# A fused attention and mixture-of-experts kernel: order of work at the seam between its two layers

## Chip, cores and metric

One core of a Trainium2 chip runs the kernel. The time is that of the device for one execution, in microseconds (us); lower is better. TensorE (PE) multiplies, VectorE (DVE), ScalarE (ACT) and GpSimd (POOL) work elementwise, SyncE (SP) issues transfers. GpSimd can't read PSUM.

## What is computed

```python
kv = einsum('bhsd,bhse->bhde', softmax_over_s(k), v)       # b 4, h 8, s 576, d 64
x = einsum('bhsd,bhde->bhse', softmax_over_d(q), kv)       # as 2304 tokens x 512
x = (1 / (1 + exp(-(x @ w_gate))) * (x @ w_val)) @ w_out   # inner width 1536
logits = x @ w_gate2                                       # 8 experts
e, g = argmax(logits), softmax(logits)[e]
# each expert takes its first `capacity` (576) tokens, in order of the tokens
out[token] = g * (relu(x[token] @ w1[e]) @ w2[e])          # inner width 1024, 0 where dropped
```

## The kernel before

The first layer (attention and the dense gated product) goes in six tiles of 384 tokens. `tile` (L1187) runs over 12 chunks `f` of the inner width: a gate product (12 matmuls into `gate_ps`), the output product of chunk `f` - 2 (`output`, 9 matmuls into three `acc_ps` banks), and a value product (12 matmuls into `val_ps`). Every operand is split into a high and a low float32r part, so every product is three matmuls (hi hi, hi lo, lo hi). ScalarE applies the sigmoid and keeps `h_hi`, VectorE multiplies gate by value (L965), GpSimd makes `h_lo` (L553). `site(u, f, m)` lets each engine put in steps at place `m` of chunk `f` (0 after the gate, 1 after the output, 2 after the value): attention of a later tile, routing of the tile before, and in the last tile the first expert's weights and gather.

Routing of a tile: 24 logit sums on VectorE (L898), `choose` (L904), `rank_sums` on PE (L1159), `ranks` on VectorE (L915), which needs ScalarE's exponential (`logits_exp`, L699), then three scatters of `(token, weight)` into a slot table in DRAM by GpSimd (`scatter_slots`, L518). After the last tile `counts` on PE and `listed` on VectorE make the list of the other experts; `list_ready` tells of it.

The second layer takes one expert at a time, 576 slots in two halves of 288. The slot list is fetched from the table, six indirect gathers (`gather`, L526, three for each half) bring rows into `xr_buf`, `turn_rows` (L1206) transposes them: turn `k` is half `k // 4`, chunk `k % 4`, into one of the two banks `attn_ps` and `misc_ps`. `rows_high` (ScalarE, L725) and `rows_low` (VectorE, L977) split each into `xd_hi` and `xd_lo`; turn `k` waits for the remainder of turn `k` - 2. `hidden` runs 16 units of 12 matmuls into `gate_ps` and `val_ps` by turns (L1084 to L1086); `result` runs five chunks of rows (L1252 to L1254, the last L1259 to L1262) into two `acc_ps` banks, each waiting for `y_set` of the chunk two before.

The first expert is known early: it is the one of token 0, and its expert is taken once more in the loop if later tokens came to it. Its slots and rows are fetched during the last tile (`FIRST_GATHER`, chunk 8). After the last value product PE turns its rows in four pairs: turns 0 to 3, output 10, turns 4 to 7, output 11 (L1276 to L1282). Then come `hidden(0, True)`, `result(0, 0)` with the rank sums after its step 0 and the counts after its step 6 (L1284), and three more results. ScalarE copies all eight turns, then the last tile's rows (`rows_out`), then runs `first_hidden` (L731: a Relu into `h_act`, then `hid_hi`); GpSimd makes the low parts from `h_act` (L573 to L582), and after them scatters the last tile's slots.

The other experts run in a loop of each engine (`Fori`). PE: `result(i, 4)` with the next expert's turns 0 to 3 between its steps, `hidden(i + 1)` with turns 4 to 7, `result(i + 1, 0..3)`. GpSimd, in the loop, waits until the old rows are turned (L620), fetches two slot lists (`fetch_slots`, L589, L623), gathers, scatters results (L608) and fetches the places of the next (L595). SyncE loads the experts' weights: after `list_ready` the four pieces of `w1` of the second expert (L474 to L479), in the loop the `w2` pieces, then the next `w1` (L480 to L490). ScalarE splits a piece (L723) and VectorE makes its remainder (L975); ahead of the loop they do the second expert's `w1`: ScalarE's order is result 0, result 1, pieces 0 and 1, result 2, pieces 2 and 3, result 3 (L787 to L794).

The order of all this is written out by hand, and engines meet in semaphores alone.

Of the kernel before, what the change touches and what calls it, by code (L numbers as in the profile page):

```python
# [15 lines left out]
G = 96  # L16
# [3 lines left out]
def linear_attention_moe_moe(nc, q, k, v, w_gate, w_val, w_out, w_route, w1, w2, out, capacity):  # L20
# [32 lines left out]
    LAST = TILES - 1  # L53
    assert D == KC * P and 2 * DH == P and KC == PAIRS and J * G == S and GH * G == HALF and TILES * T == N
# [6 lines left out]
    with ExitStack() as ctx:  # L61
# [117 lines left out]
        spare = sb("spare", [1, 1], U32)  # L179
# [89 lines left out]
        FIRST_GATHER = (8, 0)  # L269
        FIRST_SPLITS = {(3, 2): ("w1", 0), (4, 2): ("w2", 0), (5, 2): ("w1", 1), (6, 2): ("w2", 1),  # L270
# [76 lines left out]
        def read_by(b):  # L347

            return (S * (b + 1) - 1) // T

# [4 lines left out]
        def _(sp):  # L355
# [89 lines left out]

            def fetch_first(e0):
                slots_src = slot_dram.rearrange("(c s g p) w -> c s p g w", s=2, g=GH, p=G)
                places_src = slot_dram.rearrange("(c r) w -> c r w", r=SLOTS)
                sp.wait_ge(scattered[0], 16 * TC * (LAST // 2 + 1))
                sp.wait_ge(scattered[1], 16 * TC * (LAST // 2))  # L450
                for s in range(2):
                    sp.dma_start(in_slots[:, GH * s:GH * (s + 1), :], slots_src[bass.ds(e0, 1), s].rearrange("o p g w -> (o p) g w")
                                 ).then_inc(first_fetched, 16)
# [40 lines left out]
        def _(pool):  # L494
# [91 lines left out]
            slots_src = slot_dram.rearrange("(c s g p) w -> c s p g w", s=2, g=GH, p=G)  # L586
            places_src = slot_dram.rearrange("(c r) w -> c r w", r=SLOTS)

            def fetch_slots(e):  # L589

                for s in range(2):
                    src = slots_src[bass.ds(e, 1), s].rearrange("o p g w -> (o p) g w")
                    pool.dma_start(in_slots[:, GH * s:GH * (s + 1), :], src).then_inc(slots_fetched[s], 16)
# [24 lines left out]
            with pool.Fori(0, n) as i:  # L618
# [3 lines left out]
                pool.wait_ge(filled, 16)  # L622
                fetch_slots(e)  # L623
# [12 lines left out]
            pool.tensor_tensor(spare[:, :], empty[0:1, 0:1], empty[0:1, 1:2], ALU.add)  # L636
# [7 lines left out]
        def _(act):  # L644
# [80 lines left out]
            def rows_high(t, k):  # L725

                s, c = k // KC, k % KC
                act.wait_ge(xd_turned, 16 * t + 2 * k + 2)
                act.activation(xd_hi[:, c, HALF * s:HALF * (s + 1)], turn_ps[k % 2][:, 0:HALF], ACT.Copy).then_inc(xd_hi_set, 1)

            def first_hidden():  # L731

                for k in range(UNITS):
                    s, f = k // FC2, k % FC2
                    act.wait_ge(h1_summed, k + 1)
                    if k >= 2:
                        act.wait_ge(h1_lo_set, k - 1)
                    act.activation(h_act[:, k % 2, 0:HALF], h1_ps[k % 2][:, 0:HALF], ACT.Relu).then_inc(h1_kept, 1)
                    act.wait_ge(h1_kept, k + 1)
                    act.activation(hid_hi[:, f, HALF * s:HALF * (s + 1)], h_act[:, k % 2, 0:HALF], ACT.Copy).then_inc(h1_hi_set, 1)  # L740
# [41 lines left out]

            act.wait_ge(out_summed, TC * FC * TILES)
            first_hidden()
# [23 lines left out]
        def _(dve):  # L808
# [168 lines left out]
            def rows_low(t, k):  # L977
# [3 lines left out]
                dve.tensor_tensor(xd_lo[:, c, cols], turn_ps[k % 2][:, 0:HALF], xd_hi[:, c, cols].bitcast(F32),  # L981
# [65 lines left out]
            for u in range(TILES):  # L1047
# [29 lines left out]
        def _(pe):  # L1077
# [100 lines left out]
            def site(u, f, m):  # L1178
# [27 lines left out]
            def turn_rows(t, k):  # L1206

                s, c = k // KC, k % KC
                ps = turn_ps[k % 2]
                if k >= 2:  # L1210
                    pe.wait_ge(xd_lo_set, TURNS * t + k - 1)
                if c == 0:
# [5 lines left out]
            def hidden(t, first=False):  # L1218

                for k in range(UNITS):  # L1220
                    s, f = k // FC2, k % FC2

                    if not first:
                        pe.wait_ge(h1_lo_set, UNITS * t + k - 1)
                    elif k >= 2:
                        pe.wait_ge(h1_kept, k - 1)
                    if s == 0 and f % 2 == 0:
                        pe.wait_ge(w1_lo_set, PIECES2 * t + f // 2 + 1)

                    def ready(c):  # L1230
                        if f == 0:
                            pe.wait_ge(xd_lo_set, TURNS * t + KC * s + c + 1)
                    slots = slice(HALF * s, HALF * (s + 1))
                    product(h1_ps[k % 2][:, 0:HALF], [(w1_cols(w1_hi, c, f), w1_cols(w1_lo, c, f), xd_hi[:, c, slots], xd_lo[:, c, slots])
                                                      for c in range(KC)], ready).then_inc(h1_summed, 1)
                    if not first and k < KC:
# [37 lines left out]
            for u in range(TILES):  # L1274
                tile(u)
                for c in range(KC):  # L1276
                    if u < LAST:
                        x_of(u + 1, c)
                    else:
                        turn_rows(0, 2 * c), turn_rows(0, 2 * c + 1)  # L1280
                    if c % 2:
                        output(u, FC - LAG + c // 2)  # L1282
# [36 lines left out]
```

## Time and profile before

| what | value |
|---|---|
| median of 3 runs | 763.17 us (762.61 to 764.96) |
| the profiled execution's own time | 764.7 us |
| its span in the profile | 763.1 us |
| PE busy | 725.1 us, 95% |
| VectorE, ScalarE, GpSimd busy | 381.3, 297.8, 268.1 us |
| HBM read, written | 49.32, 15.00 MB |

Times in the rows are microseconds from the span's start unless marked ns. In an order of time a row is: start, duration, engine, line, operation, what is written `<-` what is read, shape, count, and in brackets how long the engine had been idle and what ended that. PEld is PE's weight load. In the issues of transfers the last number is the median time in us from issue to landing. Ends of matmuls are modelled: they are pipelined, so a duration is longer than the distance to the next start.

### The profile page before, as it was taken

What the parts mean: (1) busy time and instruction counts of PE and PEld (TensorE: products, weight loads), DVE (VectorE), ACT (ScalarE), POOL (GpSimd) and SP (SyncE); (2) the same over time, 40 slices, a digit from 0 to 9 for tenths busy, and PEclk for the clock granted to TensorE, in tenths of its full rate; (3) what the DMA queues carried; (4) which work ended last, traced back from release to release, by engine and by line L of the source; (5) the groups of instructions that cost most, each with busy time, mean ns of one, the idle gap of its engine ahead of it and who ended that gap; (6) DMA issues with size and microseconds to landing.
All of it is one profiled execution on the core that took longest, in us unless ns stands there. A gap on an engine that the chain in (4) does not pass through costs nothing.

```text
span 763.1 us, 11443 instructions
## 1 busy us (share of the span) xinstructions
PE 725.1 (95%) x4292; PEld 655.2 (86%) x4292; DVE 381.3 (50%) x849; ACT 297.8 (39%) x511; POOL 268.1 (35%) x240
## 2 busy tenths in 40 slices
PE   1899999999999999999999999998997999999996
PEld 1698899999899988998999989997985997988984
DVE  7754533553485745674365328623952442433532
ACT  2675643113343464454421231433533333433432
POOL 4575741221332432332322122351554442241202
PEclk9999999999999999999999999999998999999999
DMA  9992199800111212111100011340105542351231
GB/s 213 267 292 49 43 124 156 230 2 1 42 46 49 48 33 56 47 49 31 43 0 1 1 42 56 110 118 2 42 1 154 192 130 99 117 172 72 100 124 48
DMA packets 87989, 64.94 MB, mean 85 GB/s; under 512 B 47364, under 2 KB 77576, under 8 KB 87816
## 3 DMA queue, kind: packets, MB, share of 16 engines
q1 hardware_dynamic: 83592, 54.85, 29.9%
q0 software_dynamic: 4352, 9.49, 4.0%
q8 instruction: 29, 0.48, 0.3%
q14 instruction: 16, 0.13, 0.1%
HBM read 49.32 MB, written 15.00 MB: 84 GB/s over the span
## 4 chain that ended last, share of the span: by engine, by line
PE 87%; DVE 4%; DMA 2%; issue 2%; ACT 2%; POOL 1%; SPq 0%; POOLq 0%; DVEq 0%; ACTq 0%
PE val_ps L1084 9%; PE val_ps L1086 9%; PE val_ps L1085 9%; PE gate_ps L1084 9%; PE gate_ps L1086 8%; PE gate_ps L1085 8%; PE acc_ps L1155 7%; PE acc_ps L1157 7%; PE acc_ps L1156 7%; PE acc_ps L1254 3%; PE acc_ps L1253 3%; PE acc_ps L1252 3%; PE attn_ps L1113 1%; PE misc_ps L1131 1%; DVE k_part L832 1%
## 5 line engine op out<-in xcount | busy, mean ns | idle before, releaser
L553 POOL TENSOR_TENSOR h_lo<-h_act,h_hi 128x384 fp32r<-128x384 f32 x72 | 82.5, 1146 | 259.1 <-ACT h_hi L713 259.1
L713 ACT ACTIVATE h_hi<-h_act 128x384 fp32r<-128x384 f32 x72 | 37.8, 525 | 230.0 <-DVE h_act L965 230.0
L965 DVE TENSOR_TENSOR h_act<-val_ps,h_act 128x384 f32<-128x384 f32 x72 | 40.0, 555 | 167.6 <-PE val_ps L1086 167.4
L898 DVE SCALAR_TENSOR_TENSOR product_buf<-row_buf,wr_all 128x512 bf16<-128x512 f32 x144 | 120.9, 881 | 0.6 <-ACT row_buf L685 0.5
L1084 PE MATMUL gate_ps<-x_hi,wg_hi 128*128 128x384 f32 x288 | 98.5, 342 | 0.5 <-ACT h_act L710 0.5
L1084 PE MATMUL val_ps<-x_hi,wv_hi 128*128 128x384 f32 x288 | 98.6, 342 | 0.0
L1086 PE MATMUL val_ps<-x_hi,wv_lo 128*128 128x384 f32 x288 | 96.8, 336 | 0.0
L1085 PE MATMUL val_ps<-x_lo,wv_hi 128*128 128x384 f32 x288 | 96.6, 335 | 0.0
L1086 PE MATMUL gate_ps<-x_hi,wg_lo 128*128 128x384 f32 x288 | 96.6, 335 | 0.0
L1085 PE MATMUL gate_ps<-x_lo,wg_hi 128*128 128x384 f32 x288 | 96.4, 335 | 0.0
L1155 PE MATMUL acc_ps<-wo_hi,h_hi 128*128 128x512 f32 x216 | 88.8, 411 | 0.0
L1157 PE MATMUL acc_ps<-wo_hi,h_lo 128*128 128x512 f32 x216 | 85.3, 395 | 0.0
L1156 PE MATMUL acc_ps<-wo_lo,h_hi 128*128 128x512 f32 x216 | 85.2, 394 | 0.0
L975 DVE TENSOR_TENSOR w_lo<-w_raw,w_hi 128x1024 fp32r<-128x1024 f32 x36 | 44.5, 1237 | 79.2 <-ACT w_hi L723 78.9
L1084 PEld LDWEIGHTS val_ps<-x_hi,wv_hi 128*128 128x128 f32 x288 | 54.1, 188 | 2.4
L1084 PEld LDWEIGHTS gate_ps<-x_hi,wg_hi 128*128 128x128 f32 x288 | 54.2, 188 | 2.1 <-issue 1.1
L1085 PEld LDWEIGHTS val_ps<-x_lo,wv_hi 128*128 128x128 f32 x288 | 54.1, 188 | 1.9
L1085 PEld LDWEIGHTS gate_ps<-x_lo,wg_hi 128*128 128x128 f32 x288 | 54.1, 188 | 0.4 <-issue 0.2
L1086 PEld LDWEIGHTS gate_ps<-x_hi,wg_lo 128*128 128x128 f32 x288 | 54.1, 188 | 0.0
L1086 PEld LDWEIGHTS val_ps<-x_hi,wv_lo 128*128 128x128 f32 x288 | 54.0, 188 | 0.0
L608 POOL DMA_INDIRECT out_rows<-y_row,out_slots x20 | 22.6, 1131 | 87.2 <-ACT y_row L759 50.9
L710 ACT ACTIVATE h_act<-gate_ps 128x384 f32<-128x384 f32 x72 | 35.4, 491 | 40.5 <-PE gate_ps L1086 40.2
(187 smaller groups left out, 1498.8 us busy)
## 6 DMA issues: line engine op xcount, KB each, us to landing
w_raw<-in_moe_w SPq DMA_DIRECT2D x36, 512.0 KB, 6.2
k_buf<-in_k SPq DMA_DIRECT2D x16, 288.0 KB, 3.2
q_buf<-in_q SPq DMA_DIRECT2D x32, 144.0 KB, 3.7
v_buf<-in_v SPq DMA_DIRECT2D x32, 144.0 KB, 3.6
moe_rows<-row_buf SPq DMA_DIRECT2D x18, 256.0 KB, 2.2
out_rows<-zeros SPq DMA_DIRECT2D x1, 4608.0 KB, 23.4
wg_raw<-in_moe_w_gate SPq DMA_DIRECT2D x6, 512.0 KB, 8.3
wv_raw<-in_moe_w_val SPq DMA_DIRECT2D x6, 512.0 KB, 7.0
```

Of the source, the lines that this page charges most:

```text
L553: pool.tensor_tensor(h_lo[:, s, :], h_act[:, s, :], h_hi[:, s, :].bitcast(F32), ALU.subtract).then_inc(h_lo_set, 1)
L710: act.activation(h_act[:, s, :], gate_ps[:, 0:T], ACT.Sigmoid).then_inc(gate_opened, 1)
L713: act.activation(h_hi[:, s, :], h_act[:, s, :], ACT.Copy).then_inc(h_hi_set, 1)
L898: dve.scalar_tensor_tensor(out=product_buf[:, x % 2, :], in0=row_buf[:, g, :], scalar=1.0, in1=wr_all[:, e, :], op0=ALU.mult, op1=ALU.mult ...
L965: dve.tensor_tensor(h_act[:, s, :], val_ps[:, 0:T], h_act[:, s, :], ALU.mult).then_inc(gated, 1)
L975: dve.tensor_tensor(lo, raw, hi.bitcast(F32), ALU.subtract).then_inc(w1_lo_set if kind == "w1" else w2_lo_set, 1)
L1084: pe.matmul(ps, whi, xhi, start=n == 0, stop=False)
L1085: pe.matmul(ps, whi, xlo, start=False, stop=False)
L1086: mm = pe.matmul(ps, wlo, xhi, start=False, stop=last)
L1155: pe.matmul(ps, h_hi[:, s, tokens], wo_hi[:, f, :], start=f == 0, stop=False)
L1156: pe.matmul(ps, h_hi[:, s, tokens], wo_lo[:, f, :], start=False, stop=False)
L1157: pe.matmul(ps, h_lo[:, s, tokens], wo_hi[:, f, :], start=False, stop=f == FC - 1).then_inc(out_summed, 1)
```

## The change

PE turns three of the first expert's rows at place (11, 1) of the last tile, ahead of its last value product. After that product come output 10, turn 3, unit 0, output 11, unit 1, turn 4, unit 2, turn 5, unit 3, turn 6, unit 4, turn 7, and the other units. For the first expert a third bank (`rank_ps`) takes turns. ScalarE and VectorE follow that order: copies 0 to 3 and unit 0's Relu ahead of `rows_out`, copies 4 to 7 between units, remainders 4 to 7 between logit sums. The rank sums stand after step 3 of the first result, the counts after step 0 of the second. SyncE instead of GpSimd fetches the slot lists of the loop: the second expert's ahead of its `w1` loads, behind a wait for the last scatters; the others between the loads of `w2` and `w1`. GpSimd waits for the lists alone, and at its end makes two more one-element sums.

```diff
+        FIRST_TURNS, TURNED_AHEAD = (FC - 1, 1), 3
+        def turn_bank(t, k):
+            return (turn_ps + (rank_ps,))[k % 3] if is_first(t) else turn_ps[k % 2]
@@ SyncE
+            def fetch_slots(e):
+                for h in range(2):
+                    src = slots_src[bass.ds(e, 1), h].rearrange("o p g w -> (o p) g w")
+                    sp.dma_start(in_slots[:, GH * h:GH * (h + 1), :], src).then_inc(slots_fetched[h], 16)
...
             e1 = sp.value_load(expert_list[0:1, 1:2], min_val=0, max_val=E - 1)
+            for h in range(2):
+                sp.wait_ge(scattered[h], 16 * TC * (TILES // 2))
+            fetch_slots(e1)
             sp.wait_ge(h1_summed, UNITS)
             for j in range(PIECES2):
                 load_piece2(e1, "w1", j)
...
                 e = sp.value_load(expert_list[0:1, bass.ds(i + 2, 1)], min_val=0, max_val=E - 1)
+                for h in range(2):
+                    sp.wait_ge(gathered[h], 16 * GH * i + 32 * GH)
+                fetch_slots(e)
                 sp.wait_ge(h1_summed, UNITS * i + 2 * UNITS)
@@ GpSimd, in the loop
-                pool.wait_ge(filled, 16)
-                fetch_slots(e)
@@ GpSimd, behind the loop
-            pool.tensor_tensor(spare[:, :], empty[0:1, 0:1], empty[0:1, 1:2], ALU.add)
+            pool.tensor_tensor(spare[:, 0:1], empty[0:1, 0:1], empty[0:1, 1:2], ALU.add)
+            for h in range(2):
+                pool.wait_ge(slots_fetched[h], 16 * n + 16)
+                pool.tensor_tensor(spare[:, h + 1:h + 2], empty[0:1, 0:1], empty[0:1, 1:2], ALU.add)
@@ ScalarE
+            def first_hidden(k):
+                s, f = k // FC2, k % FC2
+                act.wait_ge(h1_summed, k + 1)
+                if k >= 2:
+                    act.wait_ge(h1_lo_set, k - 1)
+                else:
+                    act.wait_ge(out_summed, TC * (FC * TILES - 1))
+                act.activation(h_act[:, k % 2, 0:HALF], h1_ps[k % 2][:, 0:HALF], ACT.Relu).then_inc(h1_kept, 1)
+                act.wait_ge(out_summed, TC * FC * TILES)
+                act.wait_ge(h1_kept, k + 1)
+                act.activation(hid_hi[:, f, HALF * s:HALF * (s + 1)], h_act[:, k % 2, 0:HALF], ACT.Copy).then_inc(h1_hi_set, 1)
...
-                    for k in range(TURNS):
-                        rows_high(0, k)
+                    for k in range(KC):
+                        rows_high(FIRST, k)
+                    first_hidden(0)
                 rows_out(u)
-            act.wait_ge(out_summed, TC * FC * TILES)
-            first_hidden()
+            for k in range(1, UNITS):
+                if k <= TURNS - KC:
+                    rows_high(FIRST, KC + k - 1)
+                first_hidden(k)
             logits_exp(LAST)
@@ VectorE
-                    for k in range(TURNS):
-                        rows_low(0, k)
+                    for k in range(KC):
+                        rows_low(FIRST, k)
             for x in range(TC * E):
+                if x % 2 and x // 2 < TURNS - KC:
+                    rows_low(FIRST, KC + x // 2)
                 logit_sum(LAST, x)
@@ TensorE
+                if u == LAST and (f, m) == FIRST_TURNS:
+                    for k in range(TURNED_AHEAD):
+                        turn_rows(FIRST, k)
...
-                if k >= 2:
+                if is_first(t) and k == 0:
+                    pe.wait_ge(ranks_read, LAST)
+                    pe.wait_ge(qT_ready, 2 * PAIRS * B)
+                if k >= 2 and not is_first(t):
                     pe.wait_ge(xd_lo_set, TURNS * t + k - 1)
+                elif k >= 3:
+                    pe.wait_ge(xd_lo_set, k - 2)
...
+            output(LAST, FC - 2)
+            for k in range(TURNED_AHEAD, KC):
+                turn_rows(FIRST, k)
+            unit(FIRST, 0)
+            output(LAST, FC - 1)
+            for k in range(1, UNITS):
+                unit(FIRST, k)
+                if k <= TURNS - KC:
+                    turn_rows(FIRST, KC + k - 1)
+            result(0, 0, lambda f: rank_sums(LAST) if f == 3 else None)
+            result(0, 1, lambda f: counts() if f == 0 else None)
-            hidden(0, True)
-            result(0, 0, lambda f: rank_sums(LAST) if f == 0 else counts() if f == 6 else None)
-            result(0, 1)
             result(0, 2)
             result(0, 3)
```

`unit(t, k)` is the body of the old loop of `hidden`: a unit waits for the low part two units before, or for the first expert for its Relu, units 0 and 1 of the first expert for the last gate and value to be read.

## Rows read from the trace of the kernel before

**Rows 1.** The page's chain that ended last, shares of the span by engine.
```profile
PE 87%; DVE 4%; DMA 2%; issue 2%; ACT 2%; POOL 1%; SPq 0%; POOLq 0%; DVEq 0%; ACTq 0%
```

**Rows 2.** Windows: length, busy PE, PEld, DVE, ACT, POOL, PEclk, DMA share, GB/s.
```profile
526.51:535.80 9.29, 6.91 (x43) 5.51 (x42) 4.41 (x10) 4.48 (x11) 1.00 (x1) 1.00 0.00 0
535.80:561.25 25.45, 25.45 (x193) 25.44 (x192) 22.52 (x53) 13.57 (x32) 17.31 (x21) 1.00 0.09 32
584.90:590.33 5.43, 0.01 (x2) 0.01 (x1) 0.00 (x0) 0.00 (x0) 4.21 (x5) 0.68 0.45 122
```

**Rows 3.** PE's order of time: its waits in the seam and at the counts.
```profile
528.81 0.47 PE L1215 MATMUL attn_ps<-ident,xr_buf 96*128 96x96 f32 x3 [1.64 <-DVE xd_lo L981]
533.01 0.47 PE L1215 MATMUL attn_ps<-ident,xr_buf 96*128 96x96 f32 x3 [0.75 <-DVE xd_lo L981]
...
566.63 0.17 PE L1173 MATMUL rank_ps<-seen,ones 128*128 128x8 bf16 x1 [0.23 <-DVE ids L938]
```

**Rows 4.** The chain in order of time, ahead of the third turn: start, length, what.
```profile
527.80 0.40 ACT xd_hi L729
528.29 0.47 DVE xd_lo L981
```

**Rows 5.** PE's order of time: last result chunk to next unit, second and third expert.
```profile
583.82 0.39 PE L1260 MATMUL acc_ps<-w_hi,hid 128*128 128x512 f32 x1
...
590.33 0.74 PE L1215 MATMUL attn_ps<-ident,xr_buf 96*128 96x96 f32 x3 [5.42 <-DMA xr_buf<-moe_rows,in_slots]
...
595.65 0.38 PE L1084 MATMUL gate_ps<-xd_hi,w_hi 128*128 128x288 f32 x1
...
644.60 0.39 PE L1260 MATMUL acc_ps<-w_hi,hid 128*128 128x512 f32 x1
...
648.18 0.47 PE L1215 MATMUL attn_ps<-ident,xr_buf 96*128 96x96 f32 x3
...
649.62 0.38 PE L1084 MATMUL gate_ps<-xd_hi,w_hi 128*128 128x288 f32 x1
```

**Rows 6.** The chain in order of time, ahead of the second expert's gathers.
```profile
569.51 5.08 DMA slot_table<-entry,slot
...
577.11 5.63 DMA in_slots<-slot_table
```

**Rows 7.** Order of time of SyncE's queue and GpSimd: `w1` loads, first gather.
```profile
571.25 2.09 SPq L444 DMA_DIRECT2D w_raw<-in_moe_w  x4
...
583.58 2.03 POOL L528 DMA_INDIRECT xr_buf<-moe_rows,in_slots  x1 [5.76 <-DMA in_slots<-slot_table]
```

**Rows 8.** VectorE's order of time: the end of the last tile's choice.
```profile
557.92 0.57 DVE L913 TENSOR_TENSOR onehot<-logit,best 128x24 bf16<-128x24 f32 x1
```

**Rows 9.** Transfers: last scatters; SyncE's lists; 507 to 520 (three rows); 488 to 500; 583 to 591.
```profile
slot_table<-entry,slot POOLq DMA_INDIRECT x3, 3.3
...
in_slots<-slot_table SPq DMA_DIRECT2D x2, 2.2 KB, 1.8
...
q0 software_dynamic: 384, 1.18, 29.8%
...
w_raw<-in_moe_w SPq DMA_DIRECT2D x2, 512.0 KB, 5.1
xr_buf<-moe_rows,in_slots POOLq DMA_INDIRECT x6, 4.5
...
w_raw<-in_moe_w SPq DMA_DIRECT2D x2, 512.0 KB, 4.0
...
xr_buf<-moe_rows,in_slots POOLq DMA_INDIRECT x6, 3.1
```

**Rows 10.** Order of time of ScalarE and VectorE: result 2, fourth piece of `w1`, its remainder.
```profile
580.47 0.67 ACT L759 ACTIVATE y_row<-acc_ps,out_slots 128x512 f32<-128x512 f32 x1
...
582.43 1.06 ACT L723 ACTIVATE w_hi<-w_raw 128x1024 fp32r<-128x1024 f32 x1 [0.34 <-DMA w_raw<-in_moe_w]
...
583.52 1.23 DVE L975 TENSOR_TENSOR w_lo<-w_raw,w_hi 128x1024 fp32r<-128x1024 f32 x1 [0.18 <-ACT w_hi L723]
```

More of the change, by code:

```diff
@@ L53, in linear_attention_moe_moe @@
     LAST = TILES - 1
+    FIRST = 0
     assert D == KC * P and 2 * DH == P and KC == PAIRS and J * G == S and GH * G == HALF and TILES * T == N
@@ L178, in linear_attention_moe_moe @@
         empty = sb("empty", [G, 2], U32)
-        spare = sb("spare", [1, 1], U32)
+        spare = sb("spare", [1, 3], U32)
         first_e = sb("first_e", [1, 1], I32)
@@ L349, in read_by, with is_first @@
             return (S * (b + 1) - 1) // T
+        def is_first(t):
+            return isinstance(t, int)
+        def turn_bank(t, k):
+            return (turn_ps + (rank_ps,))[k % 3] if is_first(t) else turn_ps[k % 2]
         block = ctx.enter_context(nc.Block())
@@ L451, in fetch_first @@
                 for s in range(2):
-                    sp.dma_start(in_slots[:, GH * s:GH * (s + 1), :], slots_src[bass.ds(e0, 1), s].rearrange("o p g w -> (o p) g w")
+                    sp.dma_start(in_slots[:, GH * s:GH * (s + 1), :], first_src[bass.ds(e0, 1), s].rearrange("o p g w -> (o p) g w")
                                  ).then_inc(first_fetched, 16)
@@ L584, in _ @@
                 scatter_slots(LAST, g)
-            slots_src = slot_dram.rearrange("(c s g p) w -> c s p g w", s=2, g=GH, p=G)
             places_src = slot_dram.rearrange("(c r) w -> c r w", r=SLOTS)
[L589 to L593, printed above, removed]
             def fetch_places(e):
@@ L728, in rows_high @@
                 act.wait_ge(xd_turned, 16 * t + 2 * k + 2)
[L729 to L735, printed above, removed]
-                    if k >= 2:
[L737 to L740, printed above, removed]
+                act.activation(xd_hi[:, c, HALF * s:HALF * (s + 1)], turn_bank(t, k)[:, 0:HALF], ACT.Copy).then_inc(xd_hi_set, 1)
+            def first_hidden(k):
[9 more added lines that the diff above has]
+                act.activation(hid_hi[:, f, HALF * s:HALF * (s + 1)], h_act[:, k % 2, 0:HALF], ACT.Copy).then_inc(h1_hi_set, 1)
             def hidden(t):
@@ L980, in rows_low @@
                 cols = slice(HALF * s, HALF * (s + 1))
-                dve.tensor_tensor(xd_lo[:, c, cols], turn_ps[k % 2][:, 0:HALF], xd_hi[:, c, cols].bitcast(F32),
+                dve.tensor_tensor(xd_lo[:, c, cols], turn_bank(t, k)[:, 0:HALF], xd_hi[:, c, cols].bitcast(F32),
                                   ALU.subtract).then_inc(xd_lo_set, 1)
@@ L1216, in turn_rows, with unit, ready, hidden @@
                 mm.then_inc(xd_turned, 2)
-            def hidden(t, first=False):
-                for k in range(UNITS):
[L1221 to L1236, printed above, removed]
+            def unit(t, k):
+                s, f = k // FC2, k % FC2
+                if not is_first(t):
+                    pe.wait_ge(h1_lo_set, UNITS * t + k - 1)
+                elif k >= 2:
+                    pe.wait_ge(h1_kept, k - 1)
+                else:
+                    pe.wait_ge(gate_opened, FC * TILES)
+                    pe.wait_ge(gated, FC * TILES)
+                if s == 0 and f % 2 == 0:
+                    pe.wait_ge(w1_lo_set, PIECES2 * t + f // 2 + 1)
+                def ready(c):
+                    if f == 0:
+                        pe.wait_ge(xd_lo_set, TURNS * t + KC * s + c + 1)
+                slots = slice(HALF * s, HALF * (s + 1))
+                product(h1_ps[k % 2][:, 0:HALF], [(w1_cols(w1_hi, c, f), w1_cols(w1_lo, c, f), xd_hi[:, c, slots], xd_lo[:, c, slots])
+                                                  for c in range(KC)], ready).then_inc(h1_summed, 1)
+            def hidden(t):
+                for k in range(UNITS):
+                    unit(t, k)
+                    if k < KC:
                         turn_rows(t, KC + k)
@@ L1275, in _ @@
                 tile(u)
-                for c in range(KC):
-                    if u < LAST:
+                if u < LAST:
+                    for c in range(KC):
                         x_of(u + 1, c)
[L1279 to L1282, printed above, removed]
-            hidden(0, True)
-            result(0, 0, lambda f: rank_sums(LAST) if f == 0 else counts() if f == 6 else None)
-            result(0, 1)
+                        if c % 2:
+                            output(u, FC - LAG + c // 2)
+            output(LAST, FC - 2)
[9 more added lines that the diff above has]
+            result(0, 1, lambda f: counts() if f == 0 else None)
             result(0, 2)
```

6 lines of the change are left out of this document (3 added, 3 removed).

## The prediction

> **What bounds the kernel now.** I began with the shares of the chain that ended last [rows 1]: TensorE (PE) holds 87% of it, so only a stretch in which PE stands still can give much. A table of windows then shows where the two layers meet [rows 2]. In the 9.29 us in which the last tile ends and the first expert's rows are turned, PE is busy for 6.91 us. In the 5.43 us before the second expert's rows are turned it does nothing, and its mean granted clock is 0.68 of full. PE's order of time names the waits [rows 3]: 1.64 and 0.75 us for VectorE's `xd_lo` in the first stretch, and 0.23 us for VectorE at the counts. In the first stretch three engines pass one bank round: a turn, ScalarE's copy (0.40 us), VectorE's remainder (0.47 us), with two banks only, and the copies can't begin before ScalarE has kept the tile's last `h_hi` [rows 4].
>
> The large wait is in [rows 5]. The second expert's first transpose starts 5.42 us late, released by the gather. From the first instruction of the last chunk of the result (583.82) to the next expert's first unit (595.65) pass 11.83 us; the same stretch one expert later (644.60 to 649.62) takes 5.02 us. The difference, 6.8 us, is idleness and a half clock. What is ahead of the gather is read from the chain [rows 6]: the last scatter into the slot table takes 5.08 us to land, GpSimd then fetches the slot list, which takes 5.63 us, because SyncE's four loads of `w1` were issued at 571.25 and fill the DMA engines. Only at 583.58 does the first gather start [rows 7]. Each step lies on this chain, so its start moves with the time at which the last tile's routing is done.
>
> **The change, part by part.** Every time below is one of the profiled execution, whose span is 763.1 us; its own time is 764.7 and the median of the three runs 763.17. I take the saving off the median.
>
> *Turns in the seam.* The eight turns, copies and remainders remain eight. Three turns go ahead of the last value product, where their rows are long gathered, with the rank bank as third bank; the fourth stands behind output 10, by which time the first copies and remainders are done. Output 11 follows unit 0, so it covers the fourth's chain. So both waits (1.64 + 0.75 = 2.39 us) go [rows 3]. The three turns delay the last product, its gating and `h_hi` by three transposes; the cover is output 10. The fourth turn waits for the first remainder. With the copy and remainder times of [rows 4], that remainder ends at about 529.6, output 10 at about 529.4: 0.2 us of wait. Unit 0 needs the fourth remainder only in its last quarter, within 0.1 us of its end. Pipeline refills after the two old waits are worth some 0.2 to 0.3 us more than their recorded idleness. Net: -2.4 us, between -1.0 (if ScalarE's order costs) and -2.7.
>
> *ScalarE's order.* Unit 0's second copy now waits for output 11, with the three row copies and the fifth turn's copy behind it, and unit 1's Relu behind those. Worked through, that Relu ends some 0.3 us before unit 3 needs its bank: nothing, but if this cover is gone it costs PE the excess one for one. VectorE's logits have four remainders put between them and end about 1 us later than before; earlier the choice ended at 558.49 [rows 8]. PE's units now end at 561.25 - 2.4 = 558.85, and the ranks, moved from step 0 to step 3 of the first result, start at about 561.6, behind the choice. The counts, moved to the second result, find their input: -0.2 us [rows 3]. GpSimd is busy for 17.31 of the 25.45 us of the sixteen units (1.59 each) [rows 2], and two or three more of its split low parts now run beside VectorE's logits. Two `h_act` slots are the cover; were it gone, its busy share says that a unit has 0.5 us of room on average, so I take 0, and 0.5 us in all as the end.
>
> *Slot lists by SyncE.* Routing ends 2.4 us earlier, so the last scatter starts at 569.51 - 2.4 = 567.1. It lands after 3.3 to 5.1 us [rows 6, 9]. With no loads of `w1` behind it I take 3.8, near the lower end: 570.9. SyncE is ready before that: its first `w1` issue, at 571.25 [rows 7], waited for the list alone, which is now some 2 us earlier. It issues two lists, landing in 1.8 us as SyncE's two earlier ones did [rows 9], and GpSimd gathers from about 574 instead of 583.58. Three gathers, 1.2 us apart, then start by 576.4 and land at 579.5 to 581, while PE's first four chunks end at 583.82 - 2.6 = 581.2. So the 5.42 us wait and the half clock go. In the expert loop the lists are also fetched ahead; there the gathers had slack, worth 0. SyncE's wait for the old gathers is met before it is reached. The two small sums at GpSimd's end lie ahead of an idle stretch: 0.
>
> **What is late next: the second expert's `w1`.** SyncE's loads stand behind the scatters' wait and two lists: first issue at about 572.15, 0.9 us later than now (0.3 to 2.2 by the scatter's ends). And six gathers now run beside them. Before, the fourth piece was there at 582.43 and its remainder ended at 584.75 [rows 10]; the rows' first remainder follows it on VectorE (0.47) and the third turn waits for that: 2.8 us from landing to third turn. Third turn to first unit is 649.62 - 648.18 = 1.44 [rows 5]. What do the gathers add? Nearest is the earlier pair: two loads beside six gathers landed in 5.1 us, two loads alone in 4.0 [rows 9]. That is 1.1 for most of the gathers, so 1.5 for all; the ends are 0 and 3.9 (between 507 and 520 the gathers' 384 packets took 29.8% of all sixteen DMA engines' time, 3.9 of 13 us).
>
> The sum: 582.43 + 0.9 + 1.5 = 584.8 for the fourth piece, + 2.8 + 1.44 = 589.1 for the first unit, against 595.65: **-6.6 us**. On the way PE waits for `y_set[2]`, since that copy is behind the second piece's on ScalarE (ended 581.14 [rows 10], now about 583), so some 1.8 us, and about 1 us at the third turn; both lie inside the sum. All later stages move rigidly. 763.17 - 6.6 = **756.6 us**. With both terms at their ends: 582.43 + 0.3 + 4.24 = 587.0 gives 754.5, and 582.43 + 2.2 + 3.9 + 4.24 = 592.8 gives 760.3.
>
> A small fetch beside the `w1` loads took 5.63 us, against 1.8 alone [rows 6, 9], as if it stood behind their backlog; gathers beside two loads took 4.5 against 3.1 [rows 9], which is sharing. The Trainium skill ("DMA: Bandwidth & Descriptors", Queues, rings and completion order) says that each DMA engine goes round its queues and drains one packet of each in turn. By that rule the gathers share and the loads pay for it, near the 3.9 end, which would make the sum 759.0; by the backlog reading the gathers pay, which is the second rival.
>
> **Rivals.**
> - *Nothing delays `w1` noticeably* (chance 0.17). For it: even beside two loads the gathers' packets held less than a third of the engines [rows 9], and mixed traffic can fill gaps. Then the loads give 754.5; PE's own path (581.2 + 5.02 = 586.2, saving 9.4) gives 753.7 as the floor.
> - *The gathers stay the bound* (0.15). They queue behind the loads like the list did, and land 0.3 us behind the fourth piece, at about 585.1. First turn to first unit then takes up to the 5.32 us of before with its slower clock [rows 5]: 590.4, so 757.9, or 759.5 if the list itself is late by 1.5. Against it: the lists are now issued ahead of the loads.
> - *The early wait takes all back* (0.05 within 0.3%, 0.03 slower). One mechanism: SyncE, in order, holds `w1` behind scatters and lists, and the loads then crawl. No change needs the fourth piece at about 591.4, and 2.3 us slower needs 595.65 + 2.3 - 4.24 = 593.7, over 11 us later than now. The price is one us for each us past 591.4. Both unknown ends together give 588.5, so this takes something that no row shows. At 595 the first unit would start at 599.2 and the time be 766.8.
> - *The seam gives nothing* lies within the forecast: everything from routing on starts 2.4 us later, 759.
>
> **Numbers.** Forecast 0.60, rivals 0.17, 0.15 and 0.08. Faster by over 0.3% (2.3 us, about what a measurement of this kernel can tell from no change) means under 760.9: 0.60 + 0.17 + 0.15 = 0.92. Same 0.05, slower 0.03. The range runs from the floor, 753.7, to the upper end of the unknown terms, 760.3.
>
> **What would show it.** Right: turns 0 to 2 ahead of the last value product, waits in the seam under 0.5 us; first unit 2.4 us earlier in routing; lists issued by SyncE at 571 to 572, first gather near 574; no gather wait at the second expert's first turn and no half clock; there instead a PE wait for `y_set[2]` and one for VectorE at the third turn, with the fourth `w1` piece near 584.8 as their cause; from then on 53.97 us for an expert, as from 595.65 to 649.62 [rows 5]. Wrong: a transpose that still waits for a gather; a `w1` piece after 587; a PE wait over 1 us in the first expert's units; or a longer expert in the loop.

## The result and the profile after

The changed kernel took 758.09 us (median of 4 runs) where the kernel before took 764.07 us (4 runs, the three shown and one more): ratio 0.9918, 95% interval 0.9892 to 0.9944. A second series, 12 runs beside 35, gave 0.9913 (0.9883 to 0.9943). The forecast was 756.6 against 763.17, a ratio of 0.9914.

The profiled execution of the changed kernel has a span of 759.9 us, only 3.2 less than that of before. The table of windows says where the rest is. First the kernel before, then the changed one: tile 0 from its first gate product to the next tile's, and the stretch from the last tile's first gate product to the end (columns as in [rows 2]).

```profile
37.01:124.62 87.61, 86.57 (x543) 78.69 (x541) 39.16 (x66) 51.19 (x79) 48.87 (x30) 1.00 0.75 121
455.17:763.10 307.93, 292.78 (x1721) 264.01 (x1719) 138.49 (x305) 111.78 (x202) 103.71 (x111) 0.99 0.31 98
```
```profile
36.50:129.77 93.27, 88.06 (x542) 79.91 (x541) 39.15 (x66) 51.47 (x79) 48.86 (x30) 0.98 0.76 125
460.47:759.87 299.40, 290.93 (x1721) 262.79 (x1719) 139.96 (x305) 110.94 (x202) 98.65 (x107) 0.99 0.31 101
```

From the last tile on 8.5 us are gone; tile 0, which the change doesn't touch, is 5.7 us longer. One row of PE's order of time in the changed kernel holds most of that:

```profile
124.86 1.65 PE L1160 MATMUL rank_ps<-q_T,kv_bd 128*128 128x192 f32 x4 [4.19 <-DVE x_lo L895]
```

The first experiment shows it to be no fixed part of the program. Times below are therefore also given from the last tile's first gate product: 455.17 before, 460.47 after.

**The seam and the first expert.** Windows of the changed kernel: first turns to unit 0, units, results 0 to 3, last chunk to first turn, first turn to first unit, one expert.

```profile
529.71:535.14 5.43, 5.39 (x34) 4.63 (x33) 1.32 (x4) 1.42 (x4) 1.01 (x1) 1.00 0.00 0
535.14:563.91 28.77, 28.77 (x216) 28.35 (x215) 24.30 (x54) 15.85 (x38) 17.86 (x20) 1.00 0.08 28
563.91:586.12 22.21, 22.21 (x107) 18.06 (x105) 10.24 (x40) 7.50 (x10) 10.25 (x12) 1.00 0.36 111
586.12:588.46 2.34, 1.08 (x6) 0.46 (x4) 0.78 (x1) 0.90 (x1) 1.82 (x2) 1.00 0.76 209
588.46:592.23 3.77, 3.77 (x24) 2.94 (x25) 2.51 (x4) 1.85 (x5) 3.00 (x3) 1.00 0.52 168
592.23:646.29 54.06, 53.86 (x332) 48.17 (x330) 21.41 (x41) 20.54 (x37) 16.56 (x19) 1.00 0.42 137
```

The 2.38 us of PE's idleness in the seam [rows 2, 3] and the wait at the counts are gone; the clock is 1.00 in every window. The first result starts 103.4 us after the last tile's start, before 106.1 (561.25 - 455.17): 2.6 us. From the second expert's first unit to the end it is 167.6 us, before 167.5 (763.10 - 595.65), so the expert loop neither gained nor lost. What is left of idleness stands ahead of the second expert's first turn. PE's order of time there:

```profile
586.12 0.39 PE L1305 MATMUL acc_ps<-w_hi,hid 128*128 128x512 f32 x1
...
588.46 0.47 PE L1253 MATMUL attn_ps<-ident,xr_buf 96*128 96x96 f32 x3 [1.26 <-DMA xr_buf<-moe_rows,in_slots]
...
590.87 0.41 PE L1253 MATMUL attn_ps<-ident,xr_buf 96*128 96x96 f32 x3
```

The wait for the gather is 1.26 us instead of 5.42 [rows 5], there is none for `y_set[2]` at 586.12, and none at the third turn (590.87). The chain in order of time tells what set the gather's landing:

```profile
572.62 3.50 DMA slot_table<-entry,slot
...
576.86 2.52 DMA in_slots<-slot_table
...
582.66 5.75 DMA xr_buf<-moe_rows,in_slots
```

Against [rows 6] the scatter lands 1.6 us sooner after its start and the list takes less than half. The third gather takes 5.75 us; alone a gather took 3.1 [rows 9]. Its landing is the release of PE. SyncE's queue, GpSimd and ScalarE in order of time:

```profile
576.33 0.88 SPq L462 DMA_DIRECT2D in_slots<-slot_table  x2
```
```profile
580.20 0.93 POOL L554 DMA_INDIRECT xr_buf<-moe_rows,in_slots  x1 [6.61 <-DMA in_slots<-slot_table]
```
```profile
562.68 0.41 ACT L761 ACTIVATE h_act<-gate_ps 128x288 f32<-128x288 f32 x1 [0.83 <-POOL hid L606]
...
564.49 0.41 ACT L761 ACTIVATE h_act<-val_ps 128x288 f32<-128x288 f32 x1 [0.86 <-POOL hid L606]
...
565.46 1.28 ACT L722 ACT_TABLE_LOAD   x1
...
583.89 0.67 ACT L784 ACTIVATE y_row<-acc_ps,out_slots 128x512 f32<-128x512 f32 x1
...
587.56 1.06 ACT L744 ACTIVATE w_hi<-w_raw 128x1024 fp32r<-128x1024 f32 x1 [1.92 <-DMA w_raw<-in_moe_w]
```

The fourth piece of `w1` is there at 587.56, that is 127.1 us after the last tile's start; before it was 127.3 (582.43 - 455.17). Its loads were issued 0.8 us later and ended no later. One more small thing: units 14 and 15 wait 0.83 and 0.86 us for GpSimd's low parts on ScalarE (before, one unit did, for 0.88 us). PE felt nothing of it, but the last tile's exponential stands behind them on ScalarE, and routing came only 2.2 us earlier where the first result came 2.6 us earlier.

### The profile page after: what moved, and what is told of

It is laid out like the page before. It is cut to its first block, busy times and chain, and to the rows that moved or that the text cites. A ratio compares the mean times of both kernels' runs of the same rounds, so it can differ in the third digit from the quotient of the medians.

```text
span 759.9 us, 11481 instructions
## 1 busy us (share of the span) xinstructions
PE 724.5 (95%) x4292; PEld 655.1 (86%) x4292; DVE 382.8 (50%) x849; ACT 297.1 (39%) x511; POOL 263.0 (35%) x236
## 4 chain that ended last, share of the span: by engine, by line
PE 86%; DVE 4%; ACT 2%; POOL 2%; DMA 2%; issue 2%; another core or an unknown queue 1%; SPq 0%; DVEq 0%; POOLq 0%; ACTq 0%
PE val_ps L1113 9%; PE val_ps L1115 9%; PE val_ps L1114 9%; PE gate_ps L1113 8%; PE gate_ps L1115 8%; PE gate_ps L1114 8%; PE acc_ps L1184 7%; PE acc_ps L1186 6%; PE acc_ps L1185 6%; PE acc_ps L1299 3%; PE acc_ps L1298 3%; PE acc_ps L1297 3%; PE attn_ps L1142 1%; DVE k_part L859 1%; PE misc_ps L1160 1%
```

## Experiments

In the table the columns are us from the last tile's first gate product, in each kernel's one profiled execution: routing done, third gather landed, fourth `w1` piece landed, the second expert's first unit, the end. "Wait" is PE's longest wait at the second expert's turns. The ratio is of timed runs to runs of the kernel before.

| kernel | routed | gather 3 | piece 4 | first unit | end | wait | ratio (95%) |
|---|---|---|---|---|---|---|---|
| before | 110.8 | 135.1 | 127.2 | 140.5 | 307.9 | 5.42 | |
| changed | 108.6 | 127.9 | 127.1 | 131.8 | 299.4 | 1.26 | 0.9918 (0.9892 to 0.9944) |
| a0_after | 108.7 | 128.6 | 127.5 | 132.5 | 300.1 | 1.92 | 0.9913 (0.9883 to 0.9943) |
| e1_seam | 108.6 | 133.1 | 125.4 | 138.9 | 306.3 | 6.44 | 0.9970 (0.9944 to 0.9996) |
| e2_lists | 112.4 | 132.4 | 131.4 | 136.3 | 303.8 | 1.19 | 0.9936 (0.9906 to 0.9965) |
| e3_w1_first | 108.7 | 132.3 | 125.6 | 138.0 | 305.6 | 5.59 | 0.9989 (0.9954 to 1.0024) |
| e5_ranks_back | 108.7 | 128.5 | 126.9 | 132.3 | 299.9 | none | 0.9900 (0.9831 to 0.9969) |
| e6_exp_early | 107.8 | 128.5 | 127.5 | 132.3 | 299.9 | 1.76 | 0.9888 (0.9851 to 0.9925) |
| e7_unit_behind | 108.6 | 129.4 | 128.9 | 133.3 | 300.8 | 2.76 | 0.9907 (0.9873 to 0.9940) |
| e8_gather_after_w1 | 108.7 | 132.8 | 126.3 | 139.0 | 306.7 | 6.06 | 0.9972 (0.9944 to 0.9999) |
| e9_paced | 108.7 | 128.5 | 128.0 | 132.3 | 299.9 | 1.78 | 0.9902 (0.9865 to 0.9939) |
| e10_gather_first | 108.7 | 126.3 | 133.5 | 138.9 | 307.9 | 7.14 | 0.9975 (0.9950 to 1.0001) |
| e11_lists_behind | 108.7 | 133.1 | 125.5 | 138.5 | 306.1 | 6.44 | one run alone |
| e12_wait_only | 108.7 | 130.9 | 125.7 | 137.3 | 304.8 | 4.17 | 0.9957 (0.9927 to 0.9987) |

### The changed kernel again

> The changed kernel once more. Theory A (the change saves 8.7 us from the last tile on, 763.1 - 524.4 against 759.9 - 529.9 us in the two profiles, and the other 5 us of the changed kernel's profiled execution are a stall of 4.2 us with a slower clock at the end of tile 0 that comes and goes in any execution): from the first turn to the end about 230 us in this profile too, with or without the stall; if it is without, a time of about 755 to 757 us, ratio 0.989 to 0.992. Rival B (the changed program lengthens tile 0 by itself, by where its instructions lie or by its transfers): the stall is in this profile again, about 760 us. Rival C (the saving of the seam varies with the transfers): the stretch from the first turn on is longer than 231 us.

The stall of 4.19 us is not there, and the span is 755.7 us. Windows from the last tile's start, and PE's one wait:

```profile
455.61:755.66 300.05, 290.93 (x1721) 262.81 (x1719) 139.91 (x305) 111.12 (x202) 98.35 (x107) 0.99 0.32 100
```
```profile
584.28 0.47 PE L1253 MATMUL attn_ps<-ident,xr_buf 96*128 96x96 f32 x3 [1.92 <-DMA xr_buf<-moe_rows,in_slots]
```

The two profiles of one program differ by 4.2 us in span and by 0.7 in this stretch. Tile 0 was longer than 91 us in four of the fourteen profiles (the changed kernel's first, e3, e11, e12), 87.4 to 88.3 in the others. So rival B falls: what lengthens tile 0 comes and goes. Of the kernel before there is only one profile, without the stall, so how often it has it is not known; its 35 runs reach from 762.9 to 773.4 us.

### Each part alone

e1_seam is the changed kernel with the lists as before (the same is undone in SyncE's loop, and GpSimd's last sums go):

```diff
-            for h in range(2):
-                sp.wait_ge(scattered[h], 16 * TC * (TILES // 2))
-            fetch_slots(e1)
...
+                pool.wait_ge(filled, 16)
+                fetch_slots(e)
```

e2_lists is the kernel before with all of that part and nothing of the seam:

```diff
+            for h in range(2):
+                sp.wait_ge(scattered[h], 16 * TC * (TILES // 2))
+            fetch_slots(e1)
             sp.wait_ge(h1_summed, UNITS)
...
-                pool.wait_ge(filled, 16)
-                fetch_slots(e)
```

> The changed order in the seam alone; GpSimd fetches the lists as before. Theory A (the two parts add up): the first result starts 2.6 us earlier counted from the tile's last output 9 than before, routing ends 2.4 us earlier, and the gather's wait of 5.4 us and the half clock stay; the whole saves 2.4 to 2.8 us, ratio 0.996 to 0.997. Rival (the seam gives nothing alone, as the second expert's wait takes it): PE's wait for the gather grows to 8 us, ratio 1.000.

> SyncE's lists alone; the seam and the counts as before. Theory A: the list is issued some 7 us earlier than GpSimd did, the first gather starts near 576.5 to 577.5 instead of 583.58, PE waits under 1.5 us for the third gather, no half clock; saves 5.8 to 6.4 us, ratio 0.992. Rival (w1 is the new bound): the fourth piece of w1 lands after 586.5 and PE's wait is for VectorE at the third turn; saves 4 to 5 us, ratio 0.994.

The seam alone gave the forecast 2.6 us at the first result, and PE's wait behind it grew to 6.44 us (row below, from PE's order of time), so that only 1.6 us were left at the first unit and 2.3 us by the ratio. The growth is the rival's, though smaller than its 8 us, and it took a part of the saving and not all; the ratio is the one that theory A gave.

```profile
587.89 0.74 PE L1246 MATMUL attn_ps<-ident,xr_buf 96*128 96x96 f32 x3 [6.44 <-DMA xr_buf<-moe_rows,in_slots]
```

The lists alone saved 4.1 us in the stretch and 4.9 by the ratio. That size is the rival's, and so is the fourth piece at 587.6; but the wait is theory A's: 1.19 us for the third gather at the first turn, with the clock kept there (a transpose of 0.47, not 0.74), and none at the third. By ratios the parts add up (2.3 + 4.9 = 7.2 against 6.6). In single profiles they fall short (1.6 + 4.1 against 7.9 and 8.5), and e2's trace shows most of the reason. Its seam has the same two waits as the kernel before, 1.64 and 0.75 us, but behind the first of them the granted clock fell to half (windows of e2):

```profile
526.50:530.75 4.25, 2.61 (x21) 2.27 (x20) 1.38 (x3) 1.56 (x5) 1.00 (x1) 1.00 0.00 0
530.75:534.16 3.41, 3.41 (x10) 2.56 (x9) 0.82 (x2) 0.34 (x1) 0.00 (x0) 0.50 0.00 0
```

In the kernel before the clock stayed at 1.00 there [rows 2]. So e2's first result starts at 107.6 us instead of 106.1 and its routing ends at 112.4 instead of 110.8. Without these 1.5 us the lists alone would have saved some 5.6 us in this stretch, an estimate from the two rows, and the parts 7.2.

### Whose transfer pays for whose

e3_w1_first puts the loads ahead of the wait and the lists; e11_lists_behind puts them between the two:

```diff
+            for j in range(PIECES2):
+                load_piece2(e1, "w1", j)
             for h in range(2):
                 sp.wait_ge(scattered[h], 16 * TC * (TILES // 2))
             fetch_slots(e1)
             sp.wait_ge(h1_summed, UNITS)
-            for j in range(PIECES2):
-                load_piece2(e1, "w1", j)
```
```diff
             for h in range(2):
                 sp.wait_ge(scattered[h], 16 * TC * (TILES // 2))
-            fetch_slots(e1)
             sp.wait_ge(h1_summed, UNITS)
             for j in range(PIECES2):
                 load_piece2(e1, "w1", j)
+            fetch_slots(e1)
```

(In e3 the wait for `h1_summed` moves with the loads.) e8_gather_after_w1 holds GpSimd ahead of `gather()`, e12_wait_only is e1 with SyncE's wait kept:

```diff
+                for j in range(PIECES2):
+                    pool.wait_ge(w1_loaded[j], 32)
                 gather()
```
```diff
+            for h in range(2):
+                sp.wait_ge(scattered[h], 16 * TC * (TILES // 2))
             sp.wait_ge(h1_summed, UNITS)
```

> As the changed kernel, but SyncE issues the second expert's four w1 loads ahead of the wait for the scatters and of the two lists. If a small transfer stands behind the loads' backlog (reading of the 5.63 us of before), the lists land 5 to 6 us after their issue, the first gather starts 3 to 4 us later than in the changed kernel and PE's wait for it grows to 4 to 6 us: 3 to 6 us slower than the changed kernel. If queues share (lists land in 2 to 3 us), it is within 1 us of the changed kernel or faster, as w1 comes earlier.

> The changed kernel, with the four w1 loads between the wait for the scatters and the two lists. Loads issued while a scatter is in flight landed their first piece 6.0 to 6.4 us after issue, loads issued behind scatters and lists 3.6 to 4.9. If the scatter in flight is what slows them, the first piece lands in 3.6 to 4.5 us here too. If it is that a load is the first read after a pause (the lists take that cost in the changed kernel), it takes 5.5 to 6.5 us. Either way the lists stand behind the loads and land 6 us or more after their issue, the gather starts near the end of the loads, and PE waits over 5 us at the first turn.

> The changed kernel, with GpSimd waiting for all four w1 pieces of the second expert before it gathers; no gather runs beside a load. If the loads paid for the gathers (forecast: 1.5 us), the fourth piece lands 1.5 us sooner after its issue, about 6.9 instead of 8.4 us. If the gathers paid, the piece lands as before (8 to 8.7 us after issue) and each gather in 3.1 us instead of 5.8 to 6.6. In both cases PE waits about 5.5 to 6.5 us at the first turn, with the half clock, and the first unit is 5.5 to 6.5 us later than in the changed kernel.

> The new seam with GpSimd's lists (as in e1), and SyncE's wait for the scatters ahead of the w1 loads kept. Two things of the second part are so told apart: that scatters and loads no longer overlap, and that the lists stand ahead of the loads. If the overlap alone mattered, the scatter lands in 3.5 to 4 us instead of 5.9, the loads need 9 us instead of 10.7 from first issue to last landing, and the first unit comes near the changed kernel's. If the order of lists and loads decides (theory), GpSimd issues its lists 1 to 1.5 us behind the first load, they land in 5.5 us or more, the first gather starts about 1.5 to 2.5 us earlier than in e1 (from the scatter's landing alone), and PE still waits over 4 us for it.

All four kept a wait of over 4 us at the first turn, as expected (5.59, 6.44, 6.06 and 4.17). Smaller things were missed: in e3 the first gather started 6.2 to 7.0 us later than in the changed kernel and a0_after, not 3 to 4; in e8 the first unit came 6.6 to 7.2 us later, not up to 6.5; in e12 the first gather started 1.3 us earlier than in e1, not 1.5 or more.

In e3 and e11 a small transfer issued behind the loads waits for them: both lists land 0.2 to 0.5 us behind the fourth piece. In e12, where GpSimd issued them beside the fourth load, they land with the third piece (586.3 and 586.5 against 586.4; the fourth is there at 587.8). The issues of transfers, for e3, e11 and e12, two lists of 2.2 KB:

```profile
in_slots<-slot_table SPq DMA_DIRECT2D x2, 2.2 KB, 7.2
```
```profile
in_slots<-slot_table SPq DMA_DIRECT2D x2, 2.2 KB, 6.7
```
```profile
in_slots<-slot_table POOLq DMA_DIRECT2D x2, 2.2 KB, 6.4
```

It is late whether SyncE or GpSimd issued it; ahead of the loads it took 2.7 (changed kernel, same view):

```profile
in_slots<-slot_table SPq DMA_DIRECT2D x2, 2.2 KB, 2.7
```

With the wait alone (e12) the first unit moved by 1.6 us against e1; the list's place ahead of the loads, fetched by SyncE, is worth the other 5. The place decides, and not the engine that fetches: e11 has SyncE's lists behind the loads and is 6.0 to 6.7 us later at the first unit than a0_after and the changed kernel.

e8 separates loads from gathers. Issues of transfers, fourth piece: changed kernel 8.4 us, e8 7.2; and e8's gathers:

```profile
w_raw<-in_moe_w SPq DMA_DIRECT2D x1, 512.0 KB, 8.4
```
```profile
w_raw<-in_moe_w SPq DMA_DIRECT2D x1, 512.0 KB, 7.2
...
xr_buf<-moe_rows,in_slots POOLq DMA_INDIRECT x6, 3.1
```

So both pay. The fourth piece took 7.8 to 9.8 us in the six profiles with four loads beside six gathers (changed, a0, e2, e5, e6, e7), 8.7 on average. That is 1.5 us more than e8's one value. In e11 and e12 hardly a gather ran beside the loads either, and their fourth piece took 7.4 and 7.9 us, so by these three profiles the gathers cost it 0.8 to 1.5 us. Each gather of the first half paid 2.5 us and more. Neither of the two clean readings in e8's expectation holds. The Trainium skill ("DMA: Bandwidth & Descriptors", Queues, rings and completion order) has each engine go round its queues packet by packet; that both kinds were slowed agrees with it, but the 6.4 us of GpSimd's list in e12, on a queue of its own (q0, the loads in q1), does not look like a turn in every round.

A last comparison is of first pieces. Issues of transfers for the first load alone: before (issued while scatters were in flight), and e11 (behind them).

```profile
w_raw<-in_moe_w SPq DMA_DIRECT2D x1, 512.0 KB, 6.4
```
```profile
w_raw<-in_moe_w SPq DMA_DIRECT2D x1, 512.0 KB, 4.6
```

e1 and e3, also issued among scatters, showed 6.2 and 6.0; e12, the changed kernel and e8, behind them, 4.9, 4.1 and 3.6 (all eleven profiles with the loads behind them: 3.5 to 4.9). The last scatter took 5.1, 5.9 and 5.3 us in before, e1 and e3, and 3.5 to 4.2 in the eleven others. e11's 4.6 us lies at the edge of its expectation's first reading and far from the second. Its loads, issued 1.7 us later than those of e1 and e3 (at 116.3 instead of 114.6), ended at the same time: e11 125.5, e1 125.4, e3 125.6.

### The ranks' place

```diff
-            result(0, 0, lambda f: rank_sums(LAST) if f == 3 else None)
-            result(0, 1, lambda f: counts() if f == 0 else None)
+            result(0, 0, lambda f: rank_sums(LAST) if f == 0 else counts() if f == 6 else None)
+            result(0, 1)
```

> The changed kernel with the rank sums after step 0 and the counts after step 6 of the first result, as before the change. In the changed kernel's profile step 0 ends some 1.5 us before VectorE's choice, so PE should wait 1.4 to 1.6 us there. Theory A (the second expert's first turn is bound by the gathers, whose chain runs through ScalarE and VectorE): that wait eats the 1.3 us wait for the gather at the first turn, and the second expert's first unit, counted from the last tile's start, moves by 0 to 0.4 us only. Rival (PE's own path bounds): it moves by the whole 1.5 us.

```profile
560.60 0.17 PE L1193 MATMUL rank_ps<-onehot,before 128*128 128x24 bf16 x1 [1.60 <-DVE onehot L940]
```

PE waited 1.60 us there and not at all at the first turn; first unit and end are those of a0_after. That wait can be moved about and costs nothing, because PE runs ahead of the gathers in any case. It is the clearest sign that the transfers bound this stretch.

### The exponential's table, and unit 0

e6_exp_early, in `first_hidden` (`warm` is a new tile of one element), and e7_unit_behind:

```diff
+                if k == 0:
+                    act.activation(warm[:, :], zeros[0:1, 0:1], ACT.Exp)
                 act.wait_ge(out_summed, TC * FC * TILES)
```
```diff
+            output(LAST, FC - 1)
             unit(FIRST, 0)
-            output(LAST, FC - 1)
```

> The changed kernel with one more exponential of one element, into a tile of its own, while ScalarE waits for the last output, so that the 1.28 us load of the table ahead of the last tile's exponential falls into that wait. Theory A (gather chain bounds): the exponential ends 1.3 us earlier, routing 0.7 to 0.9 us earlier (then VectorE's own choice is the bound), scatters, lists and gathers with it, and the first unit of the second expert 0.7 to 0.9 us earlier. Rival (w1's fourth piece and VectorE's remainder bound at the third turn, as forecast): loads move with the scatters too, so the gain is the same 0.8, but the wait stands at the third turn and not at the first.

> The changed kernel with output 11 ahead of unit 0. If putting the unit ahead hides the low part of the last h and the fourth turn's chain, PE waits 0.1 to 0.3 us for GpSimd ahead of output 11 and nothing at unit 0, so it costs 0 to 0.4 us in the first result's start. The rival, that ScalarE's row copies then come behind unit 0's Relu and PE waits for the Relu of unit 1, would show as 0.5 to 1.5 us at units 2 to 4.

In e6 routing ended 0.8 us sooner and the gathers started 0.9 us sooner, as expected, but the third landed at 128.5 like a0_after's 128.6. Its gain of 0.8 did not come. The landing seems to hang on the end of the loads and not on the gathers' start: in the seven profiles in which all four loads run beside the gathers and none is held for them (the six above and e9), the third gather lands 0.5 to 1.6 us behind the fourth piece. In e7 the seam cost nothing (first result at 103.4). The first unit was 0.8 us later than a0_after's because the loads took longer that time (piece 4 at 128.9); what unit 0's place is worth here is nothing that these runs show.

### Pacing the loads

e9_paced, then e10_gather_first, both in SyncE's loads of the second expert:

```diff
             for j in range(PIECES2):
+                if j >= 2:
+                    sp.wait_ge(w1_loaded[j - 2], 32)
```
```diff
             for j in range(PIECES2):
+                if j == 2:
+                    sp.wait_ge(gathered[0], 32 * GH)
```

> The changed kernel, with SyncE waiting for w1 piece 0 to land before it issues piece 2, and for piece 1 before piece 3, so that at most two pieces stand queued beside the gathers. If the gathers' late landing (5.8 to 6.6 us instead of 3.1) comes from standing behind the loads' backlog, the first three now land in 3.5 to 5 us, PE's wait at the first turn (1.3 to 2.8 us) goes to under 0.5, and what is late is the third turn, for VectorE's remainder of the fourth piece; the first unit comes 0 to 1 us earlier than in the changed kernel. If gathers and loads merely share bandwidth, the gathers still land 5.5 us or more after issue and nothing is gained.

> The changed kernel, with SyncE holding w1 pieces 2 and 3 until the first three gathers have landed. The first three gathers land in 3.5 to 4.5 us and PE does not wait at the first turn. Pieces 2 and 3 are issued 6 to 7 us later than in the changed kernel and land 3 to 4 us later than there, so PE waits 2.5 to 4 us for VectorE at the third turn: the bound that was forecast, with the first unit 1.5 to 3 us later than in the changed kernel.

In e9 the first gather landed in 3.3 us and the second in 4.5, but the third met pieces 3 and 4 and took 6.0. PE waits for all three, so nothing was gained. In e10 the third took 3.6 and PE had no wait at the first turn; then the fourth piece came 6 us later and the forecast's bound appeared, in full (PE's order of time):

```profile
592.14 0.74 PE L1255 MATMUL attn_ps<-ident,xr_buf 96*128 96x96 f32 x3 [7.14 <-DVE xd_lo L1010]
```

That is more than the 2.5 to 4 us expected: the two held pieces took 5.8 us each in the median beside the other gathers, and behind the long wait the clock is at half besides (0.74 for three transposes), so that 5.4 us pass from the piece to the first unit instead of the forecast's 4.24. Those 4.24 us also say how much a faster gather could still give, as an estimate: behind the fourth piece of the changed kernel (127.1) the first unit could stand at 131.3 at the earliest, and it stands at 131.8. No version measured is distinguishable from the changed kernel as the faster one.

## The prediction, point by point

- *What bounds before, and the 6.8 us in it*: right; 5.42 us of wait and the half clock became 1.26 (1.92 in a0_after) at full clock.
- *The seam, -2.4 us*: right, 2.6 at the first result. ScalarE's order, the split low parts and VectorE's later logits cost PE nothing, and routing came 2.2 us earlier, 0.4 less than the seam gained. That output 11 had to follow unit 0 to cover the fourth turn is not shown: e7 has them the other way round and its first result starts as early.
- *Ranks and counts*: right, no wait at either. But e5 shows that this cover is not needed for the time.
- *Scatter, lists, first gather*: scatter 3.5 us (3.8 taken); lists at 115.9 us after the last tile's start (forecast 570.9 - 455.2 = 115.7, plus the issue) but 2.5 to 3.5 us in flight (with a0_after) instead of 1.8; the first gather at 119.7 instead of 118.8.
- *What is late next*: the step that failed. It had the gathers land by 581 at the latest, that is 125.8, and the fourth `w1` piece at 584.8, 129.6. Measured were 127.9 and 127.1 (a0_after 128.6 and 127.5). Two terms were off. The gathers were given at most 4.6 us each and took 5.7 to 6.6 beside the loads. And the piece's landing was carried over from before with the later issue (0.9) and the gathers' share (1.5) added; those additions were about right (0.8, and 0.8 to 1.5), but the old landing held some 2 us from starting among the scatters, which fell away: from first issue to last landing the four loads took 11.2 us before, and 9.1 and 9.6 in e11 and e12, behind the scatters and with hardly a gather beside them. So PE waits for the gathers at the first turn, with the full clock, and not for `y_set[2]` and the third turn; a transpose that still waits for a gather is one of the prediction's own signs of being wrong. The mechanism is that of the second rival at a smaller price: the gathers land behind the fourth piece, but the piece came 2.1 to 2.5 us sooner than that rival had it, and the clock stayed at full through the wait of 1.26 us (1.92 in a0_after).
- *The sum*: 589.1 for the first unit is 133.9; 131.8 and 132.5 were measured, 1.5 to 2.2 us better. The time came out near the forecast all the same, as the runs saved 5.4 to 6.6 us (the lower end by the medians of the second series, the upper by its ratio) where the profiled stretches show 7.9 and 8.5. So two misses cancel in the number: the stretch gained more than was forecast, and the runs kept less of it than one profile of each shows. Part of the second is which executions were profiled: a0_after's, 757.25, lay 2.5 us below the median of its series (759.73), and that of before, 764.7, only 0.4 below the median of its 35 runs (765.12). What differs between executions besides tile 0 stays open; it would take more profiles of the kernel before.
- *Slower, or the same*: the changed kernel came nowhere near it. e10 comes closest to that mechanism, a `w1` piece at 133.5, and even it is not slower than before.

## What to carry to other kernels

Where a small transfer starts a chain (a list of slots, then gathers), issue it ahead of any bulk load; 2.2 KB took 2.7 us ahead of 2 MB and 6.4 to 7.2 behind. When a bulk load is moved, don't carry its old landing over: look at what was in flight when it was issued. And a saving ahead of a wait is worth what is left of it at the wait's end: the seam alone gained 2.6 us and kept 1.6 of them in its profile, 2.3 by its timed runs.

## What was not expected of the hardware

- Loads and scatters in flight together slowed each other: first 512 KB piece 6.0 to 6.4 us against 3.5 to 4.9, last scatter 5.1 to 5.9 against 3.5 to 4.2. Loads issued 1.7 us later, behind the scatter, ended no later (e11 against e3).
- The first half's gathers beside four loads took 5.7 to 6.6 us instead of 3.1 (changed kernel, a0_after), while the fourth load took 8.4 and 8.7 instead of 7.2 to 7.9 (e8, e11, e12).
- Behind one and the same wait of 1.64 us in the seam the granted clock stayed at full in the kernel before and was at half for 3.41 us in e2, which cost 1.5 us. One profile of each can differ by such a stretch.
- ScalarE's table load of 1.28 us could be put into an idle stretch by one small exponential, and the Relus and copies in between brought no further load: the later exponential ran without one (e6). It gained nothing here.
